# A second block's down product as seven block products with on-chip weight sums, and its up product in four rounds of one bank

## The edit

In stages 3 to 5 the down product of a pair becomes seven block products too, each over two tiles of 128 tokens with three matmuls of 256 columns, so 42 matmuls of 256 columns stand for 24 of 512. They accumulate over the eight pairs in seven banks of PSUM (`acc`). This leaves one bank (`both`) for the pair's up product, which is computed in four rounds: two products, two, two and one. After each round ScalarE copies the bank to SBUF, and a part of the down matmuls of earlier pairs stands between the rounds (`shares`). The hidden features are combined (`block_sums`, `middle_parts`, `fourth_sum`) and split into halves (`block_hi`, `block_lo`) in SBUF.

The sums of the blocks of w4 are made by GpSimd (`down_sums`) in pairs 13 to 20 and split by ScalarE and VectorE (`seven_hi`, `seven_lo`); the result is written to DRAM (`fold_dram`) and read back once for each pair of stages 3 to 5 through four buffers (`load_fold`). The splitting of w3 moves from pairs 17 to 27 to pairs 22 to 29. The largest magnitudes of w3 and w4 are found in pairs 8 to 11, and half of them by ScalarE, where VectorE found them in pairs 8 to 15. The output of a stage is scaled and added to the residual in quarters, by VectorE, ScalarE and GpSimd (`first_sum`, `add_product`, `middle_sums`, `add_sum`); the diff below is cut to the core.

```diff
 EPS = 1e-6
 UN_EXP = 9
-W_EXP = (12, 14, 12, 14, -1)
+W_EXP = (12, 14, 12, 12, -1)
...
+H_SCALE2, OUT_SCALE2 = H_SCALE / 2, OUT_SCALE * 2
...
-W3_CHUNK = dict(zip((17, 18, 20, 21, 23, 24, 26, 27), range(SLOTS)))
-W4_CHUNK = dict(zip((19, 20, 22, 23, 25, 26, 28, 29), range(SLOTS)))
+SEVEN = PAIR * GROUPS
+TOPS = PAIR + 4
+LARGEST = {8: ((), (), (0,)), 9: ((2,), (4,), (6,)), 10: ((8,), (10,), (12,)), 11: ((14,), (), ())}
+LARGEST_ACT = {8: ((), (), (1,)), 9: ((), (3,), (5,)), 10: ((7,), (9,), (11,)), 11: ((13,), (15,), ())}
+W4_CHUNK = dict(zip(range(13, 21), range(SLOTS)))
+W3_CHUNK = dict(zip(range(22, 30), range(SLOTS)))
+X_HI = {5: (0,), 6: (2, 3), 7: (5, 6)}, {5: (1,), 6: (4,)}
+X_FLIP = {5: (0,), 6: (1, 2, 3), 7: (4, 5, 6)}
+Q4, Q1, Q5, Q7, Q6, Q2, Q3 = range(7)
+T1W, T3W, T2W, T4W, B21W, B22W, B11W = range(7)
+SHARE_W = (T4W, B11W, T1W, T3W, T2W, B21W, B22W)
+SHARE_PART = (1, 1, 2, 2, 3, 4, 4)
+SHARE_RUNS = (0, 12, 23, 34, 42)
+PLAIN_RUNS = (0, 5, 10, 15, 19, 24)
...
+        h_zz, h_s13, h_zs4 = (part16(at + 2 * KB * i, 2, TOK) for i in range(3))
+        h_s2 = part16(at + 6 * KB, 2, HT)
...
+        c1, c2, zz, s13 = (part(152 * KB + 2 * KB * i, TOK) for i in range(4))
+        s2, zs4 = part(160 * KB, HT), part(161 * KB, TOK)
+        wd2 = part16(64 * KB, 4, 2, 7, HT)
+        v_sum, w_sum = part(un_at[2], TOK), part(un_at[3], TOK)
...
+        both, acc = bank[3], bank[0:3] + bank[4:8]
...
+        fold_dram = nc.dram_tensor("fold_dram", [SLOTS, P, 2 * 7 * HT], F16).ap()
...
+            def send_w4(c):
+                sp.wait_ge(wl_done[3], c + 1)
+                sp.dma_start(fold_dram[c], spread4.rearrange("p x b n -> p (x b n)")).then_inc(w4_out, 16)
+            def load_fold(m):
+                if m < 4:
+                    sp.wait_ge(g2_done, (PAIR - 1) * (GROUPS - 1) + (2, 4, 6, 7)[m])
+                else:
+                    sp.wait_ge(share_done, 7 * (m - 3))
+                sp.dma_start(wd2[:, m % 4, :, :, :].rearrange("p x b n -> p (x b n)"),
+                             fold_dram[m % SLOTS]).then_inc(fold_in[m % 4], 16)
...
+            def share(n, q, k):
+                m, s, i = n - SEVEN, *divmod(n, PAIR)
+                if k == 0:
+                    if q == Q4:
+                        pe.wait_ge(fold_in[m % 4], 32 + 16 * (m // 4 + 1))
+                    pe.wait_ge(bl_done, 4 * m + SHARE_PART[q])
+                    if n == SEVEN and q < Q7:
+                        pe.wait_ge((z11_out, z12_out, z21_out)[q], SEVEN)
+                    elif n == SEVEN:
+                        pe.wait_ge(res_done, NT * (GROUPS - 1) + q - Q7 + 1)
+                    elif i == 0 and q == Q1:
+                        pe.wait_ge(qa_out, s - GROUPS)
+                    elif i == 0:
+                        pe.wait_ge(qv_out, 6 * (s - GROUPS - 1) + {Q4: 1, Q5: 2, Q6: 3, Q7: 4, Q2: 5, Q3: 6}[q])
+                t, k = divmod(k, 3)
+                hx, wx = ((0, 0), (0, 1), (1, 0))[k]
+                block_ = (h_zz[:, hx, HT:], h_zz[:, hx, 0:HT], h_s13[:, hx, 0:HT], h_s13[:, hx, HT:], h_s2[:, hx, :],
+                          h_zs4[:, hx, 0:HT], h_zs4[:, hx, HT:])[q]
+                last = nc.tensor.matmul(acc[q][:, HT * t:HT * t + HT], block_[:, P * t:P * t + P],
+                                        wd2[:, m % 4, wx, SHARE_W[q], :], start=i == 0 and t == 0 and k == 0,
+                                        stop=i == PAIR - 1 and k == 2, skip_group_check=True)
+                if t == 1 and k == 2:
+                    last.then_inc(share_done, 1)
+            def shares(n, run):
+                if n == SEVEN or n == SEVEN + 1 and run == 0:
+                    run += 4 * (n - SEVEN)
+                    for j in range(PLAIN_RUNS[run], PLAIN_RUNS[run + 1]):
+                        down(SEVEN - 1, 1 - j // 12, j // 3 % NT, (j % 3,))
+                    return
+                for j in range(SHARE_RUNS[run], SHARE_RUNS[run + 1]):
+                    if j < 12:
+                        share(n - 2, Q2 + j // 6, j % 6)
+                    else:
+                        share(n - 1, j // 6 - 2, j % 6)
+            def pair_of_seven(n):
+                m = n - SEVEN
+                a, b = both[:, 0:HT], both[:, HT:TOK]
+                if m == 0:
+                    pe.wait_ge(wall_done, 5)
+                if m > 0:
+                    pe.wait_ge(copy_out, 5 * m)
+                product(n, a, A11, B11, False, None)
+                product(n, b, S3, T3, True, round_done)
+                shares(n, 0)
+                pe.wait_ge(copy_out, 5 * m + 1)
+                product(n, a, S2, T2, True, None)
+                product(n, b, A22, T4, True, round_done)
+                shares(n, 1)
+                pe.wait_ge(copy_out, 5 * m + 2)
+                product(n, a, S1, T1, True, None)
+                product(n, b, A12, B21, True, round_done)
+                shares(n, 2)
+                pe.wait_ge(copy_out, 5 * m + 4)
+                product(n, a, S4, B22, True, round_done)
+                shares(n, 3)
             first_sequence()
             sequence(range(3, 8))
...
-            for n in range(PAIR * STAGES):
+            for n in range(SEVEN):
                 pair(n)
-            for half in (1, 0):
-                for t in range(NT):
-                    down(PAIR * STAGES - 1, half, t)
+            for n in range(SEVEN, PAIR * STAGES):
+                pair_of_seven(n)
+            for q in (Q2, Q3):
+                for k in range(6):
+                    share(PAIR * STAGES - 2, q, k)
+            for q in (Q4, Q1, Q5, Q7, Q6, Q2, Q3):
...
+            def seven_hi(c):
+                act.wait_ge(wsc_ready, 4)
+                act.wait_ge(sum4_done, 3 * c + 3)
+                if c > 0:
+                    act.wait_ge(w4_out, 16 * c)
+                to = spread4[:, 0, :, :].rearrange("p b n -> p (b n)")
+                nc.scalar.activation(to[:, 0:1024], sum4[c % 2], ACT.Copy, scale=wscale[:, 3:4]).then_inc(wh_done[3], 1)
+                nc.scalar.activation(to[:, 1024:], raw4[c % 2][:, 0:768], ACT.Copy,
+                                     scale=wscale[:, 3:4]).then_inc(wh_done[3], 1)
...
+            def block_hi(n, g):
+                m = n - SEVEN
+                act.wait_ge((s_done, s_done, s_done, zq_done)[g], (4 * m + 1, 4 * m + 3, 4 * m + 4, 3 * m + 3)[g])
+                if m == 0:
+                    act.wait_ge((g2_done, g2_done, o_done, o_done)[g],
+                                (((PAIR - 1) * GROUPS,) * 2 + (NT * (GROUPS - 1) + 1, NT * GROUPS))[g])
+                else:
+                    act.wait_ge(share_done, 7 * m + (-5, -3, -2, 0)[g])
+                hi, frm = ((h_zz, zz), (h_s13, s13), (h_s2, s2), (h_zs4, zs4))[g]
+                nc.scalar.activation(hi[:, 0, :], frm, ACT.Relu if g == 0 else ACT.Copy).then_inc(bh_done, 1)
...
+            def pair_of_seven(n):
+                m, s, i = n - SEVEN, *divmod(n, PAIR)
+                prep = s + 1 if s + 1 < STAGES else None
+                act.wait_ge(round_done, 4 * m + 1)
+                if m == 0:
+                    act.wait_ge(z11_out, SEVEN)
+                    act.wait_ge(z21_out, SEVEN)
+                else:
+                    act.wait_ge(s_done, 4 * m - 3)
+                nc.scalar.activation(c1, both[:], ACT.Copy, scale=H_SCALE2).then_inc(copy_out, 1)
+                if m > 0:
+                    block_hi(n - 1, 2)
+                    block_hi(n - 1, 3)
+                if prep is not None and i == (0 if s == GROUPS else 2):
+                    deviation(prep)
+                act.wait_ge(round_done, 4 * m + 2)
+                if m == 0:
+                    act.wait_ge(z22_out, SEVEN)
+                    act.wait_ge(hl_done, 2 * SEVEN - 2)
+                else:
+                    act.wait_ge(zq_done, 3 * m)
+                    act.wait_ge(s_done, 4 * m)
+                nc.scalar.activation(c2, both[:], ACT.Copy, scale=H_SCALE2).then_inc(copy_out, 1)
+                if n in W3_CHUNK:
+                    up_hi(1, W3_CHUNK[n], (0,))
+                act.wait_ge(zq_done, 3 * m + 1)
+                nc.scalar.activation(c2[:, 0:HT], c2[:, 0:HT], ACT.Relu).then_inc(copy_out, 1)
+                if prep is not None:
+                    for k in X_HI[0].get(i, ()):
+                        x_hi(prep, k)
+                act.wait_ge(round_done, 4 * m + 3)
+                if m > 0:
+                    act.wait_ge(bl_done, 4 * m - 3)
+                nc.scalar.activation(zz, both[:], ACT.Copy, scale=H_SCALE2).then_inc(copy_out, 1)
+                if n in W3_CHUNK:
+                    up_hi(1, W3_CHUNK[n], (1,))
+                if i == 0 and s > GROUPS:
+                    first_sum(s - 1)
+                if prep is not None:
+                    for k in X_HI[1].get(i, ()):
+                        x_hi(prep, k)
+                act.wait_ge(round_done, 4 * m + 4)
+                if m == 0:
+                    act.wait_ge(hl_done, 2 * SEVEN)
+                else:
```

(171 more changed lines are left out.)

354 lines of the change are left out of this document (225 added, 129 removed).

## What the kernel has to compute

```python
# attention: batch 2, heads 8, sequence 768, head width 64, state decayed block by block
x = attn_out.transpose(0, 2, 1, 3).reshape(2, 768, 512)
u = x + real(fft(fft(x, axis=1), axis=2))
un = (u - mean(u)) / sqrt(var(u) + 1e-6)
x = u + maximum(un @ w1, 0) @ w2            # w1: 512 x 2048, w2: 2048 x 512
xn = (x - mean(x)) / sqrt(var(x) + 1e-6) * g
out = x + maximum(xn @ w3, 0) @ w4          # w3: 512 x 2048, w4: 2048 x 512
```

## Where the time went without the edit

| | before |
|---|---|
| time, median of 3 runs | 575.7 us (575.41 to 576.83) |
| span of the profiled execution | 574.9 us |
| instructions | 10,752 |
| HBM read and written in the span | 42.94 MB and 6.30 MB |

### One profiled run, no edit

How to read it: one execution, slowest core, us unless ns; L and a number is a source line. 1 busy time by engine, 2 the same in 40 slices (tenths; PEclk the granted TensorE clock), 3 DMA queues, 4 the chain that set the end, 5 groups by cost and what they waited for, 6 DMA issues and landing times.

```text
span 574.9 us, 10752 instructions
## 1 busy us (share of the span) xinstructions
PE 567.6 (99%) x4042; PEld 392.6 (68%) x4042; DVE 350.7 (61%) x608; ACT 245.5 (43%) x480; POOL 167.1 (29%) x157
## 2 busy tenths in 40 slices
PE   9999999999999999999999999999999999999997
PEld 5899987665666666666666666666666666666663
DVE  2446899799776776647869576975265533422223
ACT  1245657646763233324456454543232433232231
POOL 2657982375510011021295212620004300000000
PEclk9999999999999999999999999999999999999999
DMA  7999892000157346630235422132000223200001
GB/s 248 355 355 362 305 336 69 2 19 1 20 91 201 113 135 140 146 110 3 74 91 139 119 75 75 38 73 56 1 2 1 55 49 100 74 2 1 0 1 74
DMA packets 78948, 59.08 MB, mean 103 GB/s; under 512 B 39466, under 2 KB 65202, under 8 KB 78260
## 3 DMA queue, kind: packets, MB, share of 16 engines
q1 hardware_dynamic: 76548, 53.64, 32.6%
q10 hardware_dynamic: 1872, 3.21, 1.5%
q0 software_dynamic: 480, 1.57, 0.9%
HBM read 42.94 MB, written 6.30 MB: 86 GB/s over the span
## 4 chain that ended last, share of the span: by engine, by line
PE 84%; DVE 11%; POOL 2%; issue 2%; ACT 1%; DVEq 0%; ACTq 0%; POOLq 0%
PE bank L708 36%; PE bank L688 33%; PE bank L487 3%; PE bank L457 2%; PE bank L498 2%; DVE arena L1380 2%; PE bank L564 2%; DVE arena L1216 1%; PE bank L508 1%; DVE arena L1218 1%; PE bank L470 1%; PE bank L632 1%; DVE arena L1225 1%; DVE arena L1345 1%; DVE arena L1311 1%
## 5 line engine op out<-in xcount | busy, mean ns | idle before, releaser
L708 PE MATMUL bank<-arena 128*128 128x512 f16 x1152 | 287.2, 379 | 0.3
L688 PE MATMUL bank<-arena 128*128 128x256 f16 x2016 | 259.2, 273 | 0.5 <-DVE arena L1218 0.4
L688 PEld LDWEIGHTS bank<-arena 128*128 128x128 f16 x2016 | 196.4, 98 | 75.4 <-DVE arena L1424 1.5
L708 PEld LDWEIGHTS bank<-arena 128*128 128x128 f16 x1152 | 112.4, 98 | 86.9 <-issue 0.8
L1380 DVE SCALAR_TENSOR_TENSOR arena<-arena 128x512 f16<-128x512 f32 x96 | 72.8, 759 | 58.8 <-ACT arena L970 58.6
L970 ACT ACTIVATE arena<-arena 128x512 f16<-128x512 f32 x96 | 60.4, 629 | 103.7 <-DVE arena L1424 98.0
L1418 DVE SCALAR_TENSOR_TENSOR arena<-bank,arena 128x256 f32<-128x256 f32 x48 | 20.2, 420 | 66.5 <-PE bank L688 66.4
L1612 POOL TENSOR_TENSOR arena<-arena 128x512 f32<-128x512 f32 x12 | 18.6, 1575 | 90.0 <-DVE arena L1345 90.0
L1592 POOL TENSOR_TENSOR arena<-arena 128x256 f32<-128x256 f32 x16 | 16.5, 1031 | 83.3 <-DMA arena<-w 64.5
L1024 ACT ACTIVATE arena<-bank 128x256 f32<-128x256 f32 x48 | 18.3, 381 | 49.2 <-PE bank L688 49.2
L1357 DVE TENSOR_TENSOR arena<-arena 128x512 f16<-128x512 f32 x42 | 33.4, 804 | 9.5 <-ACT arena L947 9.3
(11 more groups left out here) (112 smaller groups left out, 527.0 us busy)
## 6 DMA issues: line engine op xcount, KB each, us to landing
arena<-w SPq DMA_DIRECT2D x48, 256.0 KB, 4.3
arena<-w SPq DMA_DIRECT2D x24, 512.0 KB, 4.5
arena<-attn SPq DMA_DIRECT2D x15, 512.0 KB, 5.9
arena<-attn SPq DMA_DIRECT2D x4, 1024.0 KB, 9.9
out<-arena SPq DMA_DIRECT2D x12, 256.0 KB, 2.1
x_near<-arena ACTq DMA_DIRECT2D x6, 256.0 KB, 6.5
x_far<-arena ACTq DMA_DIRECT2D x6, 256.0 KB, 5.7
arena<-c SPq DMA_DIRECT2D x1, 1153.5 KB, 9.0
```

Of the source, the lines that this page charges most:

```text
L688: last = nc.tensor.matmul(bank_, wst[:, i, wx, w, kt, :], xs[s % 2][:, x, ux, :, kt, :], start=not started and k == 0, stop=k == 5, skip_g ...
L708: last = nc.tensor.matmul(ops[t][:], hT[n % 2][:, half, hx, t * P:(t + 1) * P], wdn[:, i, wx, half * DM:(half + 1) * DM], start=first and ...
```

## Timing with the edit

The edit cost 2.4% of the run time.

The changed kernel takes 589.1 us (median of 4 runs, 587.93 to 590.68) against 575.56 us for the kernel before (now the median of 4 runs), a ratio of 1.0236 with a 95% interval of 1.0216 to 1.0256: 13.5 us slower, where 11 us faster was forecast. The profiled execution took 588.88 us, its span is 587.1 us.

A forecast was written before the change was run, and what follows sets the result against it. TensorE was taken to bound the kernel: 575.7 us, less 15.6 us of matmuls, plus 4.5 us of stalls and stage borders, gave 564.6 us, range 560.0 to 572.0.

The forecast's parts named there:

- the gain in matmuls: Second block, TensorE: 14 groups (three down or six up matmuls, 0.65 us each) replace 15 per pair; 15.6 us less over 24 pairs.
- the stalls, 4.5 us forecast: TensorE waiting on late copies of the up product's one bank, together with the stage borders: 4.5 us added.
- all added work fits under the 9.10 us of a pair: Second block, per pair: VectorE some 4.6 us, ScalarE about 5 us, GpSimd three sums of 1.03 us, all under 9.10 us.
- VectorE's new work: Per pair of the second block: three lower halves at 0.76 us, one about 0.4, four sums about 1.9; some 4.6 us.
- VectorE's overload: Second block's first stage, second pair: 4.6 us plus 2.8 splitting up weights plus 3 adding residual tiles, 10.4 us, over a pair.
- the tail of additions and stores keeps its length: End of the kernel: additions and stores were to take as long as before, so no time was added.
- The 4.55 us behind the last products: Kernel's end: 4.55 us of matmuls stood behind the last products before the change; more would stand there, already counted.
- The way in which it was said to end slower: Bank-freeing loop over ScalarE, GpSimd and VectorE outlasts a pair's matmuls: 1 us lost in each of 24 pairs, 584 us; slower 0.07.

## Looking back

### Why the prediction was wrong

**The main cause.** The change adds elementwise work that VectorE and GpSimd cannot do beside the matmuls in time, and TensorE waits for it. In stage 3, the first of the second block, VectorE's work grew from 51.7 to 73.1 us, while eight pairs of matmuls last 73.4 us; the stage took 86.2 us. With much of the two engines' work cut to 8 columns (the three sums GpSimd makes in each pair, its sums of w3 that stand in stage 3, the sums and splitting of w4, and VectorE's splitting of w3) TensorE had no wait left in the second block and the kernel took 565.9 us, 1.6% less than the kernel before; with the work it took 589.1 us, 2.4% more. Part of what this run leaves out (splitting w3, some of its sums, splitting w4 in a smaller form) is in the kernel before as well, but TensorE did not wait for it there: it was idle for less than 0.3 us from stage 1 to stage 5.

**Right: the gain in matmuls.** It was forecast that 14 groups of 0.65 us would stand for 15, 15.6 us over 24 pairs. A pair without waits went from 9.77 to 9.17 us, and the second block to its last matmul, from 239.9 us to 225.4 us without waits: 14.5 us.

**Wrong: the stalls, 4.5 us forecast.** The losses measured 13.6 us in stage 3, 4.0 in stage 4, 1.8 in stage 5 and 6.7 in stages 1 and 2, 26.1 us together. This is the step that failed: the claim that all added work fits under the 9.10 us of a pair. Four things made the term too small.

1. *The durations were too short.* VectorE's new work was put at 4.6 us a pair; by its means in stage 3 it is 6.3 us. The estimate used means of 0.76 us for 512 columns, taken where GpSimd was mostly idle. After the change GpSimd works for 103 us between 335 and 526 us where it worked for 31 us, and the same kind of operation takes 1.07 us at the mean in block 2. With 30 additions put on GpSimd where it was idle in the kernel before, the median of VectorE's splitting of 512 columns went from 0.69 to 1.24 us and single ones to 1.79 us. The Trainium skill, "SBUF — State Buffer", section "SBUF: two separate sides", says that a VectorE operation with two inputs in SBUF and a GpSimd operation that reads SBUF exclude each other for a whole instruction. The trace agrees: seven of the eight splittings beside them started while a GpSimd addition ran, and each ended 0.55 us after that addition did, so the extra time (up to 1.1 us) is less than one GpSimd addition (1.38 us at the mean there); and VectorE's additions with one operand in PSUM kept 0.425 us.

2. *VectorE's overload was seen in one pair and taken for one pair.* The sum set the new work and the splitting of w3 against a pair, but not what VectorE does besides in every pair of stage 3, above all the preparation of the next stage's tokens. The whole is 73.1 us in eight pairs, 9.1 us each, so the overload lasts for the stage. Splitting w3 takes 2.5 us a pair there, in six pairs. With this alone cut to 8 columns stage 3 fell from 86.2 to 76.2 us and the kernel to 580.0 us. It is no new load (VectorE split w3 and w4 in this stage before, in operations of 17.8 us together; now those of w3 take 17.5 us): what is new is the work on the hidden features beside it. With all work kept and ScalarE's and GpSimd's queues reordered, VectorE was busy for 80.9 of the 81.7 us of stage 3, and its subtraction of 512 columns took 1.33 us.

3. *GpSimd's other work was left out of the sum.* It has four sums of w3 (about 4.2 us) in each of the first four pairs of stage 3 beside its three per pair, and the scaling of rows behind them. On 8 columns those w3 sums gave 8.3 us in stage 3, and the kernel took 583.5 us. ScalarE's copies out of the single bank stand in its queue behind a ReLU that waits for GpSimd, 5.2 us at the worst, and TensorE then waited 4.1 us. Moving the ReLU alone, or GpSimd's sums alone, only moved the waits to later copies (586.9 and 586.7 us); a new order of both queues gave 4.5 us in stage 3 (585.2 us). The parts overlap: singly they add up to more than the 13.6 us, since any one that is taken away gives the others room.

4. *The pairs ahead of the second block were not costed.* The sums and the splitting of w4 stand in pairs 13 to 20, beside the splitting of tokens. With this work cut to 8 columns TensorE's idle time in pairs 13 to 23 went from 4.6 us to nothing and the kernel took 582.9 us. The 1.2 us in pairs 8 to 12 vary between executions, and their cause is open.

**Wrong: "the tail of additions and stores keeps its length".** From the last matmul to the end it took 3.4 us before (the last matmul ended at 571.5 of 574.9 us) and takes 7.6 us after: 4.2 us. VectorE's last addition ended 0.8 us behind the last matmul before and ends 3.7 us behind it now: two of its additions at the end take 2.75 us while GpSimd works, and four stores then go out one behind the other in 1.8 us. With one product added by VectorE alone and the stores on two queues it took 6.5 us. The 4.55 us behind the last products that the forecast named were misread, too: the chain leaves TensorE at the 21st of 30 matmuls, for the first of four additions.

**The way in which it was said to end slower** had the right place, the loop over ScalarE, GpSimd and VectorE that frees the bank, and a like size (584 us). It was spread over 24 pairs, but measured it was uneven: stages 4 and 5 lost 0.2 to 0.5 us a pair, stage 3 lost 1.7 us. It was given a chance of 0.07, since each engine alone was put below a pair's length. The stream of weight sums from DRAM was at most a small cause, of some 2 us of waits at the stage borders: with the reads cut to 1/14 the kernel took 588.0 us.

**Left open.** How much of the 12 us or so that GpSimd's three sums cost a kernel (576.6 us with them on 8 columns) is the handoff and how much is its hold on VectorE: giving them to VectorE lowered its 512-column subtraction to 0.77 us, but the kernel took 594.3 us, with VectorE nearly full in stage 3 and new waits in stage 4. A version with all work kept that beats the kernel before was not found; the quickest, with both queues reordered, took 585.2 us.

### What to carry to other kernels

Where TensorE runs without a gap, a change that shortens its work must be costed on the other engines stage by stage, with all that stands in each in-order queue in that stage, and not per loop body. Take VectorE's durations with both operands in SBUF from a stretch in which GpSimd is as busy as it will be, here 1.07 instead of 0.69 to 0.76 us. Then set each engine's work in a stage against the length that the stage is to have: here VectorE's 73.1 us against 73.4 us. When a wait only moves on as one instruction is reordered, suspect load behind the order: cut the work to a few columns and see which stage falls.

### What the runs showed of the hardware that was not expected

After the gap of 4.14 us in stage 3, TensorE's matmuls of 256 columns ran at about half speed for 5.7 us. The window of the changed kernel from the end of the gap:

```profile
388.90:395.00 6.10, 6.07 (x31) 4.39 (x32) 6.06 (x7) 2.53 (x5) 4.21 (x4) 0.53 0.01 3
395.00:401.00 6.00, 6.00 (x58) 5.38 (x56) 3.12 (x5) 4.80 (x9) 2.80 (x3) 1.00 0.45 154
```

The granted clock of 0.53 is the lower level of 1.2 GHz for nearly all of the first window; 31 matmuls were done there and 58 in the second, so the gap cost about 3 us more than its length. The Trainium skill, "Perfetto Trace Analysis", section "Matmul Optimizations", says that TensorE scales its power by its use, so that matmuls should follow each other in batches; the trace agrees here. Gaps of up to 2.1 us elsewhere in the run had no such stretch behind them. In the other runs gaps of 2.2 to 4.1 us had stretches of 3.4 us or, once, 6.8 us at the lower clock at or behind their end, but one of 2.8 us and one of 2.2 us had none.

VectorE's slowing by GpSimd came as waiting for a whole operation, and not as a shared rate. In the kernel before with GpSimd kept busy, seven of VectorE's eight splittings between 480 and 524 us started while an addition of GpSimd ran. They took from 0.76 to 1.79 us by how much of that addition was left, and each ended 0.55 us behind it. The eighth started 0.06 us ahead of an addition: it took its 0.69 us, and the addition took 1.76 us, where the quickest take 1.26 us.
